# Queries and keys of two heads in shared rows: two transfers a round in place of three, in a fused attention and expert kernel

**Profiler page.** One profiled execution on the slowest core, in us unless ns is written; L12 is line 12 of the kernel. 1 busy time (PEld: TensorE's weight loads), 2 busy tenths in 40 slices (PEclk: granted clock), 3 DMA queues, 4 the chain that ended last, 5 costly groups with the idle time before them and its releaser, 6 DMA issues.

```text
span 1101.5 us, 15124 instructions
## 1 busy us (share of the span) xinstructions
PE 1062.8 (96%) x6347; PEld 822.2 (75%) x6347; DVE 500.5 (45%) x874; ACT 334.3 (30%) x742; POOL 143.6 (13%) x155
## 2 busy tenths in 40 slices
PE   7888788999999999999999999999999999999998
PEld 4656543678788878887888788878887888788887
DVE  7888731673444344433443344334433443344331
ACT  4666521521232223212321232223212321232210
POOL 5966311100020002000200020001000100011000
PEclk8998899899999999999999999999999999999999
DMA  9999599600201020102020202020201020000111
GB/s 210 258 262 293 197 405 427 238 1 0 77 16 61 1 77 7 70 1 77 1 77 1 77 1 77 1 76 1 77 1 62 15 77 1 1 0 31 47 48 48
DMA packets 16499, 93.50 MB, mean 85 GB/s; under 512 B 2352, under 2 KB 2736, under 8 KB 12336
## 3 DMA queue, kind: packets, MB, share of 16 engines
q1 hardware_dynamic: 15568, 79.96, 21.3%
q10 hardware_dynamic: 864, 12.58, 3.4%
HBM read 87.82 MB, written 4.72 MB: 84 GB/s over the span
## 4 chain that ended last, share of the span: by engine, by line
PE 86%; DVE 7%; DMA 4%; ACT 2%; SPq 1%; issue 1%; POOL 0%; DVEq 0%; POOLq 0%
PE banks L1287 24%; PE banks L1289 24%; PE banks L1288 24%; PE banks L1249 6%; DMA ring<-in_wts 2%; PE banks L1231 1%; DMA qk<-in_k 1%; DVE plT L745 1%; DVE xT L756 1%; PE banks L1120 1%; PE banks L1166 1%; ACT pd L559 1%; PE banks L1186 1%; DVE stat L719 1%; PE banks L1066 1%
## 5 line engine op out<-in xcount | busy, mean ns | idle before, releaser
L1287 PE MATMUL banks<-w_hi,h_hi 128*128 128x512 f32 x1152 | 457.0, 397 | 0.0
L1289 PE MATMUL banks<-w_hi,h_lo 128*128 128x512 f32 x1152 | 452.2, 393 | 0.0
L1288 PE MATMUL banks<-w_lo,h_hi 128*128 128x512 f32 x1152 | 449.9, 391 | 0.0
L932 DVE SCALAR_TENSOR_TENSOR h_lo<-banks,h_hi 128x512 fp32r<-128x512 f32 (+1 forms) x320 | 203.9, 638 | 472.6 <-ACT h_hi L673 472.5
L673 ACT ACTIVATE h_hi<-banks 128x512 fp32r<-128x512 f32 (+1 forms) x320 | 177.7, 556 | 607.9 <-PE banks L1249 607.9
L1287 PEld LDWEIGHTS banks<-w_hi,h_hi 128*128 128x128 f32 x1152 | 216.9, 188 | 57.7 <-issue 11.7
L1289 PEld LDWEIGHTS banks<-w_hi,h_lo 128*128 128x128 f32 x1152 | 216.5, 188 | 51.4
L1288 PEld LDWEIGHTS banks<-w_lo,h_hi 128*128 128x128 f32 x1152 | 217.0, 188 | 46.7
L511 POOL TENSOR_TENSOR w_lo<-ring,w_hi 128x512 fp32r<-128x512 f32 x32 | 49.6, 1567 | 767.6 <-ACT w_hi L666 767.2
L1249 PE MATMUL banks<-cT,tst 128*128 128x512 f32 (+1 forms) x320 | 121.3, 381 | 0.7 <-DVE h_lo L932 0.6
L956 DVE SCALAR_TENSOR_TENSOR acc<-banks,prob,acc 128x512 f32<-128x512 f32 x126 | 93.6, 743 | 18.2 <-PE banks L1289 18.2
(11 more groups left out here) (149 smaller groups left out, 561.7 us busy)
## 6 DMA issues: line engine op xcount, KB each, us to landing
ring<-in_wts SPq DMA_DIRECT2D x16, 2048.0 KB, 7.7
ring4b<-in_wts SPq DMA_DIRECT2D x6, 2048.0 KB, 17.2
ring4a<-in_wts ACTq DMA_DIRECT2D x4, 2048.0 KB, 13.6
ring4a<-in_wts SPq DMA_DIRECT2D x4, 2048.0 KB, 12.1
vwin<-in_vwin SPq DMA_DIRECT2D x16, 384.0 KB, 9.6
qk<-in_q SPq DMA_DIRECT2D x16, 288.0 KB, 7.5
qk<-in_k SPq DMA_DIRECT2D x32, 144.0 KB, 8.5
vraw<-in_vpool SPq DMA_DIRECT2D x16, 288.0 KB
```

The lines of the kernel that those rows point to most:

```text
L932: e.scalar_tensor_tensor(out=h_lo[:, g % 2, f, 0:w], in0=z_bank(g, f)[:, 0:w], scalar=0.0, in1=h_hi[:, g % 2, f, 0:w], op0=ALU.max, op1=AL ...
L1287: e.matmul(b[:, :], h_hi[:, g % 2, f, tile], w2_hi[:, f, :], start=(f == 0), stop=False)
L1288: e.matmul(b[:, :], h_hi[:, g % 2, f, tile], w2_lo[:, f, :], start=False, stop=False)
L1289: got = e.matmul(b[:, :], h_lo[:, g % 2, f, tile], w2_hi[:, f, :], start=False, stop=(f == FT - 1))
```

**Starting point.**

| | before |
|---|---|
| median of three runs | 1103.29 us (1102.34 to 1106.91) |
| profiled execution, its own time | 1103.26 us |
| profiled execution, span | 1101.5 us |
| TensorE busy | 1062.8 us (96%) |
| VectorE busy | 500.5 us (45%) |
| ScalarE busy | 334.3 us (30%) |
| GpSimd busy | 143.6 us (13%) |
| granted TensorE clock, mean | 0.978 |

**Computes.**

```python
q_d, k_d, v_d = (a.reshape(B, H, S // 4, 4, D).mean(axis=3) for a in (q, k, v))
out_up = np.repeat(sm_attn(q_d, k_d, v_d), 4, axis=2)      # softmax attention on the pooled positions
mask = np.abs(pos[:, None] - pos[None, :]) < 4
scores = np.where(mask, scale * q @ k^T, -1e9)
out_local = softmax(scores) @ v
x = (out_up + out_local)  # as rows: N = 2304, D = 512
...
logits = x @ phi                                           # first mixture: 8 experts x 4 slots
slot_out[e] = relu((softmax(logits, 0).T @ x)[e] @ w1[e]) @ w2[e]
x = softmax(logits, 1) @ slot_out
...
P = sinkhorn(exp(x @ w_gate - max))                        # second mixture, 8 rounds
out = sum over e of P[:, e] * (relu(x @ w1[e]) @ w2[e])    # w1: 512 x 1024, w2: 1024 x 512
```

**Change tried.** On the host the transposed queries and keys of a pair are put into rows of 2 x 576 numbers: for the first head queries and then keys, for the second head keys and then queries. On chip each buffer is one row of 1,739 numbers a partition: 3 of an edge, then three spans of 576 (A, Q, B), then 8 of an edge. One transfer puts the first head's row into spans Q and B of partitions 0 to 63, another the second head's row into spans A and Q of partitions 64 to 127. Queries thus share one span, and each head's keys have a span of their own with zeros in the other head's partitions. The two windows of keys are picked by a stride of 1,152 numbers between spans A and B. The second head's local scores now come first, which the value products undo by their index. The zero fills on VectorE go from 14 to 8 instructions.

```diff
--- before.py
+++ after.py
@@ -19,7 +19,8 @@
 NB = S // (QUADS * BQ)
 SQ = BQ * NB
 EDGE = POOL - 1
-KAT = S + EDGE + BK - BQ
+ROW_A, ROW_Q, ROW_B = EDGE, EDGE + S, EDGE + 2 * S
+ROW = EDGE + 3 * S + BK - BQ
 SPH = SP // 2
 HEADS = B * H
 PAIRS = HEADS // 2
@@ -134,7 +135,7 @@
     return plan
 
 
-def program(nc, q_d, k_d, vwin_d, vpool_d, wts_d, phi_d, gate_d, ident_d, sel_d, mask_d, out_d):
+def program(nc, qk_d, vwin_d, vpool_d, wts_d, phi_d, gate_d, ident_d, sel_d, mask_d, out_d):
     F32, F32R, BF16 = mybir.dt.float32, mybir.dt.float32r, mybir.dt.bfloat16
     ALU, ACT, AX = mybir.AluOpType, mybir.ActivationFunctionType, mybir.AxisListType
     SCALE = 1.0 / float(np.sqrt(DH))
@@ -155,7 +156,7 @@
     phi = sb(whole, "phi", [P, KT, SLOTS])
     gate = sb(whole, "gate", [P, KT, E])
     first = ExitStack()
-    qk2 = sb(first, "qk2", [P, 2, 3, KAT])
+    qk2 = sb(first, "qk2", [P, 2, ROW])
     first.close()
 
     cT = sb(whole, "cT", [P, N], F32R)
@@ -163,7 +164,7 @@
     share = sb(whole, "share", [P, P])
     s_p = sb(whole, "s_p", [P, D])
     prob = sb(whole, "prob", [P, TT + 1, E + 1])
-    assert N + KT * P + P + D + (TT + 1) * (E + 1) >= 2 * 3 * KAT
+    assert N + KT * P + P + D + (TT + 1) * (E + 1) >= 2 * ROW
     ring2 = sb(whole, "ring2", [P, 2, UNIT])
 
     moe = ExitStack()
@@ -185,7 +186,7 @@
     mask = sb(attn, "mask", [P, NB * BK])
     mask_b = sb(attn, "mask_b", [P, NB * BK], BF16)
     ident_b = sb(attn, "ident_b", [P, P], BF16)
-    qk1 = sb(attn, "qk1", [P, 1, 3, KAT])
+    qk1 = sb(attn, "qk1", [P, 1, ROW])
     vwin = sb(attn, "vwin", [P, NVW, NB, P])
     vraw = sb(attn, "vraw", [SPH, NVR, POOL, 2, P])
     qk_half = sb(attn, "qk_half", [P, 2, SP, 2])
@@ -198,7 +199,7 @@
     plT = sb(attn, "plT", [P, NPT, 2 * NB, QUADS, BK])
     pdT = sb(attn, "pdT", [SPH, 2, 2, SP])
     attn.close()
-    qk = [qk2[:, 0, :, :], qk2[:, 1, :, :], qk1[:, 0, :, :]]
+    qk = [qk2[:, 0, :], qk2[:, 1, :], qk1[:, 0, :]]
     local_stat, pooled_stat = stat[:, :, :, 0:2 * NB], stat[0:SPH, :, :, 2 * NB:]
 
     mid = ExitStack()
@@ -249,7 +250,7 @@
     const_in = mark("const", ["sel", "phi", "gate"], 16)
     ident_in = mark("ident", ["ident"], 16)
     mask_in = mark("mask", ["mask"], 16)
-    qk_in = [mark(f"qk{n}", [(i, a) for i in range(n, PAIRS, NQK) for a in range(3)], 16) for n in range(NQK)]
+    qk_in = [mark(f"qk{n}", [(i, a) for i in range(n, PAIRS, NQK) for a in range(2)], 16) for n in range(NQK)]
     vwin_in = [mark(f"vwin{n}", range(n, PAIRS, NVW), 16) for n in range(NVW)]
     vraw_in = [mark(f"vraw{n}", range(n, PAIRS, NVR), 16) for n in range(NVR)]
     unit_in = [mark(f"weights{n}", [u for u in range(2 * SOFT) if UNIT_SLOT[u] == n], 16) for n in range(len(slots))]
@@ -265,7 +266,7 @@
     d_pe = mark("dispatch_pe", sums)
 
     ones_set = mark("ones", ["busy", "ones"])
-    qk_zero = mark("qk_zero", [(tile, n) for tile in range(2) for n in range(7)])
+    qk_zero = mark("qk_zero", [(tile, n) for tile in range(2) for n in range(4)])
     mask_made = mark("mask_made", ["ident", "mask"])
     lmax = mark("local_max", [(i, n) for i in range(PAIRS) for n in ("max", "less")])
     dmax = mark("pooled_max", [(i, n) for i in range(PAIRS) for n in ("max", "scaled")])
@@ -390,10 +391,8 @@
                 on.wait_ge(scored, i - NQK)
                 on.wait_ge(pscored, i - NQK)
                 on.wait_ge(qk_pooled, i - NQK)
-            e.dma_start(qk[n][:, 0, 0:S], q_d[i, :, :]).then_inc(qk_in[n].sem, 16)
-            for hd in range(2):
-                rr = slice(DH * hd, DH * (hd + 1))
-                e.dma_start(qk[n][rr, 1 + hd, EDGE:EDGE + S], k_d[i, rr, :]).then_inc(qk_in[n].sem, 16)
+            for rr, at in ((slice(0, DH), ROW_Q), (slice(DH, P), ROW_A)):
+                e.dma_start(qk[n][rr, at:at + 2 * S], qk_d[i, rr, :]).then_inc(qk_in[n].sem, 16)
 
         def load_vraw(i):
             if i >= NVR:
@@ -450,14 +449,12 @@
 
         def pool_qk(i):
             n = i % NQK
-            on.wait_ge(qk_in[n], (i, 2))
+            on.wait_ge(qk_in[n], (i, 1))
             if i:
                 on.wait_ge(qk_pooled, i - 1)
-            halves = [(qk[n][:, 0, 0:S], slice(0, P), 0)]
-            halves += [(qk[n][DH * hd:DH * (hd + 1), 1 + hd, EDGE:EDGE + S], slice(DH * hd, DH * (hd + 1)), 1)
-                       for hd in range(2)]
-            for a, (src, rr, which) in enumerate(halves):
-                src = src.rearrange("p (g j) -> p g j", j=POOL)
+            halves = ((slice(0, P), ROW_Q, 0), (slice(0, DH), ROW_B, 1), (slice(DH, P), ROW_A, 1))
+            for a, (rr, at, which) in enumerate(halves):
+                src = qk[n][rr, at:at + S].rearrange("p (g j) -> p g j", j=POOL)
                 e.tensor_tensor(qk_half[rr, which, :, :], src[:, :, 0:2], src[:, :, 2:4],
                                 ALU.add).then_inc(qk_halved.sem, 1)
                 on.wait_ge(qk_halved, (i, a))
@@ -814,12 +811,9 @@
         e.memset(ones[:, :], 1.0).then_inc(ones_set.sem, 1)
 
         def zero_edges(tile):
-            e.memset(tile[:, :, 0, S:KAT], 0.0).then_inc(qk_zero.sem, 1)
-            for hd in range(2):
-                rr = slice(DH * hd, DH * (hd + 1))
-                e.memset(tile[rr, :, 2 - hd, :], 0.0).then_inc(qk_zero.sem, 1)
-                for cols in (slice(0, EDGE), slice(EDGE + S, KAT)):
-                    e.memset(tile[rr, :, 1 + hd, cols], 0.0).then_inc(qk_zero.sem, 1)
+            for rr, cols in ((slice(0, DH), slice(0, ROW_Q)), (slice(0, DH), slice(ROW_B + S, ROW)),
+                             (slice(DH, P), slice(0, ROW_A)), (slice(DH, P), slice(ROW_B, ROW))):
+                e.memset(tile[rr, :, cols], 0.0).then_inc(qk_zero.sem, 1)
 
         zero_edges(qk2)
         on.wait_ge(ident_in, "ident")
@@ -1013,10 +1007,15 @@
             e.matmul(b[:, 0:width], busy[:, :], busy[:, :].unsqueeze(1).broadcast_to([P, width // P, P]),
                      start=True, stop=True)
 
+        def key_spans(at, n):
+            apart = (ROW_B - ROW_A) // BK
+            spans = at[:, n:n + (apart + 1) * BK].rearrange("p (c k) -> p c k", k=BK)
+            return spans[:, ::apart, :]
+
         def scores(i):
             at = qk[i % NQK]
-            on.wait_ge(qk_in[i % NQK], (i, 2))
-            on.wait_ge(qk_zero, (i >= 2, 6))
+            on.wait_ge(qk_in[i % NQK], (i, 1))
+            on.wait_ge(qk_zero, (i >= 2, 3))
             on.wait_ge(mask_made, "mask")
             if i:
                 on.wait_ge(lmax, (i - 1, "less"))
@@ -1026,8 +1025,8 @@
             for g in range(NB):
                 for j in range(QUADS):
                     n, cc = SQ * j + BQ * g, slice(BK * j, BK * (j + 1))
-                    got = e.matmul(local.rearrange("p (h b k) -> p h b k", h=2, b=NB)[cc, :, g, :], at[:, 0, n:n + BK],
-                                   at[:, 1:3, n:n + BK], start=False, stop=(g == NB - 1), tile_position=(0, BK * j))
+                    got = e.matmul(local.rearrange("p (h b k) -> p h b k", h=2, b=NB)[cc, :, g, :], at[:, ROW_Q + n:ROW_Q + n + BK],
+                                   key_spans(at, n), start=False, stop=(g == NB - 1), tile_position=(0, BK * j))
             got.then_inc(scored.sem, 1)
             on.wait_ge(qk_pooled, i)
             if i:
@@ -1064,7 +1063,7 @@
                 for hd in range(2):
                     rr = slice(DH * hd, DH * (hd + 1))
                     e.matmul(bank[MIXED[gb]][rr, 0:2 * SQ].rearrange("p (j c) -> p j c", j=QUADS)[:, :, at:at + BQ],
-                             vwin[:, i % NVW, g, rr], plT[:, i % NPT, NB * hd + g, :, 0:BQ],
+                             vwin[:, i % NVW, g, rr], plT[:, i % NPT, NB * (1 - hd) + g, :, 0:BQ],
                              start=True, stop=True, tile_position=(0, DH * hd))
             on.wait_ge(v_pooled, i)
             on.wait_ge(pdT_copied, (i, 1))
@@ -1317,6 +1316,9 @@
     def heads_t(a):
         return a.reshape(B, PPB, 2, S, DH).transpose(0, 1, 2, 4, 3).reshape(PAIRS, P, S)
 
+    qt, kt = heads_t(q), heads_t(k)
+    rows = np.concatenate([np.concatenate([qt[:, :DH], kt[:, :DH]], axis=2),
+                           np.concatenate([kt[:, DH:], qt[:, DH:]], axis=2)], axis=1)
     v2 = v.reshape(B, PPB, 2, S, DH).transpose(0, 1, 3, 2, 4).reshape(PAIRS, S, P)
     first_key = SQ * np.arange(QUADS)[:, None, None] + BQ * np.arange(NB)[None, None, :] - EDGE
     key = first_key + np.arange(BK)[None, :, None]
@@ -1333,7 +1335,7 @@
     key, inside = key.transpose(0, 2, 1)[:, None, :, :], inside.transpose(0, 2, 1)[:, None, :, :]
     seen = (np.abs(query - key) < POOL) & inside | (np.arange(BK) >= BQ)[None, :, None, None]
     mask = np.where(seen, 0.0, -MASKED).astype(np.float32).reshape(P, NB * BK)
-    arrays = {"q": heads_t(q), "k": heads_t(k), "vwin": vwin, "vpool": vpool,
+    arrays = {"qk": rows, "vwin": vwin, "vpool": vpool,
               "wts": wts, "phi": tall(moe_phi), "gate": tall(moe2_w_gate),
```

**After the run.** The edit cost 0.70% of the run time.

The changed kernel took 1112.36 us (median of 6 runs, 1110.23 to 1114.18) beside 1104.25 us of the kernel before (6 runs, 1102.34 to 1107.99): a ratio of 1.0070, 95% interval 1.0044 to 1.0096. It is slower by 0.7%, about 8 us, where 2 us less was forecast.

What follows compares the result with a forecast made beforehand. It took the attention stage as bound mostly by VectorE from about 26 us, with the expert weights streaming after it. Terms of 1.3, 0.5, 0 and 0 us were summed as 2 us earlier, giving 1101.3 us, range 1097.5 to 1104.5.

Steps and rivals of the forecast that it cites:

- A longer packet saves about 40 ns of fixed cost, 1.3 us: Query and key loads up to the fourth pair: 512 fewer packets at 40 ns over sixteen engines, 1.3 us saved.
- one issue less in each of four loads saves 0.5 us: SyncE, first four loads: one issue of about 0.55 us less in each, though data queues in DMA; 0.5 us estimated.
- the fourth pair starts 2 us earlier: Attention stage, GpSimd's start on the fourth pair's keys at 25.92 us: the summed gain, 2 us earlier.
- The bytes stay, so DMA is no slower: Query and key transfers: same bytes in half the packets, 2,048 of 4,608 bytes for 4,096 of 2,304; no slowdown in the sum.
- the rival way, The strongest way to the other side: Query transfers touching only 64 partitions move slower: fourth pair 3 us later, later rounds lose 3 us; 1109 us, slower 0.08.
- Most later rounds are led by VectorE and can't be touched by DMA: Attention stage from about 26 us: waits run mostly over VectorE, so most later rounds gain nothing from DMA.
- What the attention stage gains or loses reaches the end: After attention, remaining expert weights begin only when its last values are done, so its gain should reach the end.
- Layout, strides, zero fills and swapped heads cost nothing: Six fewer VectorE zero fills lie ahead of another wait: 0; matrix products, pooling and swapped heads keep their sizes: 0.

**Why the prediction was wrong.**

The main cause of the slowdown is that the queries, which went to all 128 partitions in one transfer, now go to 64 partitions at a time, like the keys. Only that was done to the kernel before in one run, its query transfer cut at partition 64 with the layout and the packets left alone: it took 1109.44 us for 1103.70, a ratio of 1.0042 (1.0015 to 1.0068), beside 1.0070 (1.0044 to 1.0096) for the whole change. With the changed layout and the transfers of before the time was that of before (1.0004, 0.9978 to 1.0029). So the cut is shown to cost 0.42%; whether the whole 0.70% is the cut, or a small part belongs to something else, the intervals leave open. With all transfers to 128 partitions and long packets it was 1096.87 us for 1105.79 (0.9904, 0.9874 to 0.9935).

Point by point:

- *A longer packet saves about 40 ns of fixed cost, 1.3 us, and one issue less in each of four loads saves 0.5 us, so the fourth pair starts 2 us earlier.* This failed too, though it makes only 2 of the 10 us between forecast and result. The 40 ns came from a straight line through two queues, of mean packets of 2.2 and 14.8 KB. But these queues differed in more than size: the weights of the second all go to 128 partitions, while the keys, about a quarter of the first's bytes, go to 64. The issue that fell away was that of the queries, with a median of 0.36 us and not 0.55. Between kernels that differ only in packet size, and so in the number of transfers, 4608 bytes took 235 ns as one packet and 263 as two when written to 128 partitions, 28 ns less; written to 64 they took 331 and 333, and nothing was saved. The fourth pair was started at 26.01 us for 25.92 before.
- *The bytes stay, so DMA is no slower.* This is the step that failed most: the sum held no term for the partitions a transfer covers, and the queries' transfers got slower with the cut. It stood only as the rival way, with 0.08 for slower. 4608 bytes of queries and keys took 331 ns for 298, which over 2,048 rows and sixteen engines is 2,048 x 33 / 16 = 4.2 us of all engines. The rest of the traffic suffered with it: value window packets took 206 ns for 181, another 2,048 x 25 / 16 = 3.2 us. The first DMA queue (q1, with all attention inputs) as a whole needed 243.2 us for 234.6, and the packets of all queues together 10.7 us of sixteen engines more (286.6 for 275.9), while the attention ended 9.8 us later. With the query transfer alone cut it was 5.1 us more (281.0), so this sum follows the lateness only roughly.
- *Most later rounds are led by VectorE and can't be touched by DMA.* This failed. VectorE was busy for 35.65 us of 40 in 40 to 80 us of the kernel before, but the DMA share stood at 1.00 in the same stretch: two resources were nearly full at once. With some per cent more DMA time the rounds became slower: VectorE had 28.30 us of work in 40 to 80 us, value windows landed after 15.1 us in the median for 9.6, and GpSimd waited 15.8 us for queries and keys in place of 10.4. That last wait is no measure of the loss: it was 13.7 us with the transfers of before in the changed layout, where nothing was lost.
- *What the attention stage gains or loses reaches the end.* This held, with the other sign. The last value product was 9.8 us later, the first product of the second mixture 9.9 us later, the span 9.0 us longer. In 160 to 200 us weights stream at 427 GB/s with DMA 1.01 busy, and most of them are loaded only when the attention is done, so little there can absorb a delay.
- *Layout, strides, zero fills and swapped heads cost nothing.* This held as far as the interval shows: 1.0004 (0.9978 to 1.0029) with all of them in place.
- *The strongest way to the other side: transfers to 64 partitions move slower, 1109 us.* The direction and the cause were the right ones, but they were held for unlikely. That its 1109 us lies near the measured 1112.36 is partly luck: its size was put together from 3 us at the start and 3 us later, while the trace shows no loss at the start and 9.8 us after it.

The trace of before held a warning against one fixed price a packet: its packets of 2304 bytes ran from 93 ns (a tenth were that short) to 211 ns (a tenth were longer). A fixed price can't make such a spread among packets of one size; something shared by the transfers can. It doesn't point at the 64 partitions, though: with everything written to 128 partitions the packets of 4608 bytes ran from 178 to 322 ns in the same sense.

The Trainium skill, page "SBUF — State Buffer", section "Door 1: The DMA port swizzle (why `[64,N]` ≈ `[32,N]`)", says that a transfer to partitions 0 to 63 or 64 to 127 reaches only eight of SBUF's sixteen DMA ports, and has less than two thirds of the rate of a 128-partition transfer at 1 MiB (196 for 328 GB/s). The runs agree in direction and in what turns it on and off: the packets of the same rows took 331 ns for 235, 1.41 times, in a mix with other traffic. The ports themselves are in no record here, so that the shared path is a port stays the Trainium skill's account. By the Trainium skill, same page, section "Can I just issue two DMAs to hit both halves?", two transfers, one to each half, don't make up for one to all 128; the run with the query transfer cut in two (1.0042) agrees.

**What to carry to other kernels.**

Count for each transfer the partitions that it covers before the length of its packets: here cutting the query transfer at partition 64 cost 0.4% of the whole kernel when it was all that was done, and longer packets gave nothing back that the runs could show as long as the cut was there. If two heads' data has to land at different columns in the two halves of the partitions, look first for a layout in which one transfer can write both halves at the same columns. And where the DMA share of a stretch is near 1.00, count DMA as a second leader of that stretch even if the chain of waits runs over another engine. A piece of that chain on a transfer is its time from issue to landing; what an engine stood idle for it is read from the waits (here, for value windows, 18.92 us in the chain and 1.0 us of TensorE at most).

**What the runs showed of the hardware.**

Transfers to 64 partitions also go with slower neighbours: the 3072-byte packets of the value windows, in transfers that no kernel changed, took 178 and 179 ns beside transfers to 128 partitions, 181 and 190 beside the mix of before, and 200 to 206 beside transfers to 64 partitions only. And a packet of 4608 bytes instead of two of 2304 was worth 28 ns with 128 partitions (235 for 263) and nothing with 64 (331 for 333). More than was expected lay in the other direction: the kernel before paid for the keys' two transfers too, and with all of them to 128 partitions the last value product came at 129.55 us for 136.45, though with the second head's data in a place from which its scores can't be had as they stand.
